# Another order for the seven products of a unit, with the PSUM banks and VectorE's recombination to match

**Profiler page.** How to read it: one execution, slowest core, us unless ns; L and a number is a source line. 1 busy time by engine, 2 the same in 40 slices (tenths; PEclk the granted TensorE clock), 3 DMA queues, 4 the chain that set the end, 5 groups by cost and what they waited for, 6 DMA issues and landing times.

```text
span 662.4 us, 11700 instructions
## 1 busy us (share of the span) xinstructions
PE 604.0 (91%) x4332; PEld 496.6 (75%) x4332; DVE 521.9 (79%) x1005; ACT 366.9 (55%) x682; POOL 324.2 (49%) x348
## 2 busy tenths in 40 slices
PE   8688699999999999998999997789799998998998
PEld 6555477666788778877777785689688887887896
DVE  6999999999999999999994038874845757646645
ACT  4799677678887787767766346343231332331320
POOL 0045163367695544545455557644645545645431
PEclk8897799999999999999999999899999999998999
DMA  8999562332134212332411042300010110101003
GB/s 283 363 396 353 188 215 62 113 130 72 50 112 150 84 58 78 97 108 93 128 41 37 21 142 77 128 1 0 33 64 32 66 33 1 63 1 33 1 0 143
DMA packets 29975, 67.07 MB, mean 101 GB/s; under 512 B 2784, under 2 KB 7392, under 8 KB 29792
## 3 DMA queue, kind: packets, MB, share of 16 engines
q1 hardware_dynamic: 29776, 66.27, 29.9%
q10 hardware_dynamic: 144, 0.07, 0.0%
HBM read 52.69 MB, written 13.63 MB: 100 GB/s over the span
## 4 chain that ended last, share of the span: by engine, by line
DVE 59%; PE 21%; POOL 9%; issue 8%; ACT 2%; ACTq 0%; DVEq 0%; POOLq 0%
DVE top L981 25%; DVE work L989 23%; POOL q_sum L605 5%; PE ps L1428 3%; PE ps L1430 2%; PE ps L1429 2%; PE ps L1447 2%; PE ps L1449 2%; POOL g_lo L621 2%; PE ps L1448 2%; DVE o_sb L1090 2%; DVE q_lo L1051 1%; POOL m_sb L612 1%; DVE wo_lo L1059 1%; PE ps L1292 1%
## 5 line engine op out<-in xcount | busy, mean ns | idle before, releaser
L981 DVE MAX8 top<-work 128x8 f32<-128x576 f32 x210 | 147.1, 737 | 0.0
L1428 PE MATMUL ps<-y_hi,q_hi 128*128 128x256 f32 (+1 forms) x336 | 101.4, 302 | 8.6 <-DVE g_f L1080 4.1
L989 DVE MATCH_REPLACE8 work<-top,work 128x576 f32<-128x576 f32 x140 | 102.3, 733 | 0.0
L1429 PE MATMUL ps<-y_lo,q_hi 128*128 128x256 f32 (+1 forms) x336 | 100.0, 298 | 0.0
L1430 PE MATMUL ps<-y_hi,q_lo 128*128 128x256 f32 (+1 forms) x336 | 99.9, 297 | 0.0
L905 ACT ACTIVATE m_sb<-ps 128x256 f32<-128x256 f32 (+1 forms) x72 | 27.2, 406 | 106.2 <-PE ps L1430 106.2
L612 POOL TENSOR_TENSOR m_sb<-m_sb 128x256 f32<-128x256 f32 (+1 forms) x24 | 24.3, 1011 | 105.4 <-ACT m_sb L905 105.4
L1428 PEld LDWEIGHTS ps<-y_hi,q_hi 128*128 128x128 f32 x336 | 64.4, 192 | 12.2 <-ACT m_sb L905 5.5
L684 ACT ACTIVATE p_sb<-s_sb,ends 128x576 f32<-128x576 f32 x72 | 55.4, 781 | 24.6 <-POOL span L505 24.4
L502 POOL TENSOR_SCALAR ends<-top 128x4 f32<-128x4 f32 x36 | 7.1, 198 | 123.8 <-DVE top L981 108.8
L1253 PE MATMUL ps<-win_hi,xT_parts 128*128 128x512 f32 x144 | 60.5, 420 | 5.6 <-issue 3.2
(11 more groups left out here) (128 smaller groups left out, 1611.6 us busy)
## 6 DMA issues: line engine op xcount, KB each, us to landing
v_sb<-in_v SPq DMA_DIRECT2D x36, 320.0 KB, 2.9
s_dram<-keep_sb SPq DMA_DIRECT2D x16, 576.0 KB, 5.6
s_sb<-s_dram SPq DMA_DIRECT2D x16, 576.0 KB, 3.9
k_sb<-in_kT SPq DMA_DIRECT2D x23, 288.0 KB, 3.2
w_raw<-in_w_ab SPq DMA_DIRECT2D x12, 512.0 KB, 3.6
win_raw<-in_w_in SPq DMA_DIRECT2D x4, 1024.0 KB, 8.2
wout_raw<-in_w_out SPq DMA_DIRECT2D x4, 1024.0 KB, 9.7
wo_sum<-in_w_o SPq DMA_DIRECT2D x12, 256.0 KB, 3.6
```

Of the source, the lines that this page charges most:

```text
L981: largest = nc.vector.max(top32[:, pair.par, c, 8 * r:8 * r + 8], work[:, c, :] if r else s_sb[:, pair.slot, c, :])
L989: nc.vector.match_replace(work[:, c, :], top32[:, pair.par, c, 8 * r:8 * r + 8], work[:, c, :] if r else s_sb[:, pair.slot, c, :], -3.0e38)\
L1428: nc.tensor.matmul(place, w_hi, t_hi, start=opens and k == 0, stop=False, skip_group_check=True)
L1429: nc.tensor.matmul(place, w_hi, t_lo, start=False, stop=False, skip_group_check=True)
```

**Timings so far.**

| | before |
|---|---|
| time, median of 3 runs | 664.28 us (663.48 to 664.33) |
| profiled execution, its own time | 664.36 us |
| profiled execution, span | 662.4 us |
| mean granted TensorE clock | 0.974 |
| TensorE matmul busy | 604.0 us (91%) |
| VectorE busy | 521.9 us (79%) |
| ScalarE (ACT) busy | 366.9 us (55%) |
| GpSimd (POOL) busy | 324.2 us (49%) |

**Task.**

```python
def _moe2_ref(x, w_a, w_b, w_out) -> np.ndarray:   # x is 1152 x 512, w_a and w_b 512 x 1536, w_out 1536 x 512
    a = x @ w_a
    b = x @ w_b
    return (a * b @ w_out).astype(np.float32)
```

**Patch.** The products of a unit are issued in the order 3, 2, 7, 1, 5, 4, 6 instead of 3, 2, 1, 5, 4, 6, 7. The bank that was the third of a unit goes to W and the fourth to X. VectorE's six operations of a mix do the half that needs product 7 first (W, Y, Z, then the multiply) and the half that needs product 6 last. The waits on banks and products follow. No operation is added or taken away.

```diff
--- before.py
+++ after.py
@@ -40,7 +40,7 @@
 UNITS = [(0, 0), (1, 0), (2, 0), (0, 1), (1, 1), (2, 1), (3, 0), (3, 1)]
 UNITS += [(f, cb) for f in range(4, FC2 - 2) for cb in range(2)]
 UNITS += [(FC2 - 2, 0), (FC2 - 1, 0), (FC2 - 2, 1), (FC2 - 1, 1)]
-M_ORDER = (3, 2, 1, 5, 4, 6, 7)
+M_ORDER = (3, 2, 7, 1, 5, 4, 6)
 Q_SLOT = {1: 0, 3: 1, 4: 2, 6: 3, 7: 4, 2: 5, 5: 6}
 SUM_ORDER = ((2, 1, 5, 6, 7), (5, 2, 1, 6, 7))
 PART_ORDER = ((3, 2, 1, 5, 4, 6, 7), (3, 5, 2, 1, 4, 6, 7))
@@ -309,7 +309,7 @@
 
         def banks(u):
 
-            return {name: (4 * u + n) % 6 for n, name in enumerate("YZXW")}
+            return {name: (4 * u + n) % 6 for n, name in enumerate("YZWX")}
 
         def half(cb, n):
             return slice(n * N_OF[cb], (n + 1) * N_OF[cb])
@@ -897,8 +897,8 @@
 
             def keep_products(u):
                 n = N_OF[UNITS[u][1]]
-                for at, (name, place) in enumerate((("Y", 2), ("Z", 1), ("X", 0))):
-                    act.wait_ge(product_done, 7 * u + at + 1)
+                for name, place, product in (("Y", 2, 3), ("Z", 1, 2), ("X", 0, 1)):
+                    act.wait_ge(product_done, 7 * u + M_ORDER.index(product) + 1)
                     if u >= 2:
                         act.wait_ge(mixed, 6 * (u - 2) + 6)
                         act.wait_ge(differed, 2 * (u - 2) + 2)
@@ -1063,21 +1063,23 @@
                 bank = banks(u)
                 y_out, z_out, x_out, w_out_ = (ps[:, bank[name], 0:n] for name in "YZXW")
                 c11, c22 = m_sb[:, u % 2, 0, 0:n], m_sb[:, u % 2, 2, 0:n]
+                dve.wait_ge(product_done, 7 * u + 3)
+                dve.wait_ge(differed, 2 * u + 2)
+                nc.vector.tensor_tensor(c11, w_out_, c11, ALU.add).then_inc(mixed, 1)
                 dve.wait_ge(product_done, 7 * u + 5)
-                dve.wait_ge(differed, 2 * u + 2)
-                nc.vector.tensor_tensor(c11, z_out, c11, ALU.add).then_inc(mixed, 1)
                 dve.wait_ge(mixed, 6 * u + 1)
                 nc.vector.tensor_tensor(c11, c11, y_out, ALU.subtract).then_inc(mixed, 1)
                 dve.wait_ge(product_done, 7 * u + 6)
-                nc.vector.tensor_tensor(c22, x_out, c22, ALU.add).then_inc(mixed, 1)
+                dve.wait_ge(mixed, 6 * u + 2)
+                nc.vector.tensor_tensor(c11, z_out, c11, ALU.add).then_inc(mixed, 1)
                 dve.wait_ge(mixed, 6 * u + 3)
                 if u >= 2:
                     dve.wait_ge(g2lo_done, u - 1)
+                nc.vector.tensor_tensor(g_f[:, u % 2, 0:n], y_out, c11, ALU.mult).then_inc(mixed, 1)
+                dve.wait_ge(product_done, 7 * u + 7)
+                nc.vector.tensor_tensor(c22, x_out, c22, ALU.add).then_inc(mixed, 1)
+                dve.wait_ge(mixed, 6 * u + 5)
                 nc.vector.tensor_tensor(g_f[:, u % 2, n:2 * n], z_out, c22, ALU.mult).then_inc(mixed, 1)
-                dve.wait_ge(product_done, 7 * u + 7)
-                nc.vector.tensor_tensor(c11, w_out_, c11, ALU.add).then_inc(mixed, 1)
-                dve.wait_ge(mixed, 6 * u + 5)
-                nc.vector.tensor_tensor(g_f[:, u % 2, 0:n], y_out, c11, ALU.mult).then_inc(mixed, 1)
 
             def add_out(g, t):
                 n = O_ORDER.index((g, t))
@@ -1412,13 +1414,13 @@
                 if f == 0:
                     pe.wait_ge(ylo_done[cb], PART_ORDER[cb].index(m) + 1)
                 if m == 3 and u >= 2:
-                    pe.wait_ge(mixed, 6 * (u - 2) + 3)
+                    pe.wait_ge(mixed, 6 * (u - 2) + 1)
                 if m == 2 and u >= 2:
                     pe.wait_ge(mixed, 6 * (u - 2) + 5)
+                if m == 7 and u:
+                    pe.wait_ge(mixed, 6 * (u - 1) + 4)
                 if m == 1 and u:
                     pe.wait_ge(mixed, 6 * (u - 1) + 6)
-                if m == 7 and u:
-                    pe.wait_ge(mixed, 6 * (u - 1) + 4)
                 if m in (5, 4, 6):
                     pe.wait_ge(kept_out, 3 * u + (5, 4, 6).index(m) + 1)
                 opens = m in (3, 2, 1, 7)
```

**After the run.** The kernel now needs 1.3% more time.

| | before | changed |
|---|---|---|
| time, median | 664.31 us (663.48 to 664.40, 4 runs) | 672.59 us (671.93 to 673.06, 4 runs) |
| ratio | 1 | 1.0127, 95% interval 1.0109 to 1.0144 |
| profiled execution, span | 662.4 us | 671.1 us |
| mean granted TensorE clock | 0.974 | 0.977 |
| TensorE matmul busy | 604.0 us | 604.9 us |

The change makes the kernel slower by 8.3 us. TensorE does the same work; it waits longer. The forecast was 669.7 us, with a range of 665.5 to 672.5 us: the direction was right, the size too small.

A forecast was written before the change was run, and what follows sets the result against it. The prediction took a chain through GpSimd's nine sums of weights to end last, beside a nearly full TensorE. It summed 664.3 + 6.3 + 0.5 - 1.4 = 669.7 us, range 665.5 to 672.5 us.

The forecast's parts named there:

- Late kept X: In 320 column units, product 7 ahead of product 1 delays GpSimd's second difference, low part and weight sums: nine times 0.7, +6.3 us.
- The mix grows by 0.1 us: VectorE's mix has one more step depending on the step before, about 0.1 us, on the chain in some five units: +0.5 us.
- Product 7 needs the bank after the fourth step of a mix: In the first units product 1 waited 4.1 us, twice; product 7 can run about 0.7 us earlier each time: -1.4 us.
- The waits of product 5 for kept Y: TensorE's 3.2 us of waits, which the order could relieve, come from ACT held by late weight sums; nothing was counted.
- The way to the other side: Unseen chain slack absorbs the 0.7 us, and 3.2 and 1.4 us of waits go: 659.7 us; faster by over 0.2%: chance 0.11.
- the chain: From about 455 us: kept product, GpSimd's differences, low part, sums of weights, their split, VectorE's additions freeing an output bank.

**Why the prediction was right in direction and too small in size.**

The changed order costs 8.3 us (664.31 to 672.59, ratio 1.0127, interval 1.0109 to 1.0144). The main cause is the exchange of products 7 and 1: product 1 ends one product later, and with it kept X, which is ACT's copy of it in `m_sb`, and for which GpSimd's second difference waits in each 320 column unit. In those units the sums of the weights for a coming block stand right behind it in GpSimd's queue, and through ACT's and VectorE's splits they hold up TensorE. With that one delay put into the kernel before, in the wide (320 column) units alone, the kernel took 668.88 us beside 663.87: +5.0 us. With only these two products exchanged back in the changed kernel it took 666.69 us: 5.9 us less. The rest is mainly VectorE's longer mix, the term that the prediction sized too small.

The prediction added up one cost of kept X, one of the mix and one gain in the first units. Step by step:

- **Late kept X delays the second difference by 0.7 us, nine times, +6.3 us: right, and a little high.** In the changed kernel's trace it is 0.73 us in a wide unit, and eight of the nine sums are late by it; between the first and the second sum nothing is lost (10.39 us before, 10.37 after). Eight times 0.73 is 5.8 us.
- **The mix grows by 0.1 us, in five units, +0.5 us: the term that was mis-sized.** The steps of a 256 column mix start over 2.29 us instead of 2.03, since four of its steps now wait for the one before, not three, and three of the waits follow one another on the same copy. That is 0.26 us a mix. Counted over the trace it is about 2.4 us: three first units 0.8 us, where VectorE is busy almost without a break, four blocks with five outputs 1.0 us, the end 0.6 us. Three of the four blocks and the end are shown: with VectorE's fourth and fifth step exchanged in the changed kernel (669.19 us) these blocks took 20.76 us instead of 21.02, and the end 52.8 instead of 53.4. The fourth block, from the 2nd to the 3rd sum, can't be told apart from a lower clock: it took 23.54 us, and 23.64 in the kernel with the old mix and kept X late in the wide units. With product 1 third again but VectorE's new order kept, the kernel took 666.69 us, 2.3 us above the 664.39 beside it, but its traced execution had the 0.8 us of lower clock ahead of the units as well.
- **Product 7 needs the bank after the fourth step of a mix, where product 1 had needed the last, and so runs 0.7 us earlier in two of the first units, -1.4 us: this did not come.** Product 7 does start about 0.5 us earlier there, once the later start of that stage is taken off (429.86 us against 429.55, where the stage runs 0.83 us late). But what the rest of the stage waits for is kept X, and product 1 now stands behind product 7: kept X came at 432.55 us instead of 431.24, 0.48 us later when the 0.83 us are taken off. ACT's split of the tokens' sums stands behind it in ACT's queue, and VectorE's behind that. The wait went from product 1 to product 7, and grew from 4.1 to 5.3 us. From the start to the first of the nine sums (456.8 us before, 459.0 us after) the changed kernel lost 2.14 us: 0.83 of lower clock, 0.73 of kept X, and 0.6, which is the longer mix less some 0.2 us of gain; only the 0.6 comes from the trace, as what is left over; its division is an estimate. I had counted the engine that waits, not the product that others wait for.
- **The waits of product 5 for kept Y, 3.2 us, would not go: right.** 2.3 us are left in the changed kernel's trace; they come from ACT being held by the sums of weights, which are themselves later.
- **Clock.** The 0.83 us ahead of the first unit are no work of the change: 407 to 421 us ran at a mean granted clock of 0.88 before and 0.76 after. In both, 416 to 418 us has 0.50, the lower of TensorE's two levels (1.2 GHz); after the change, 414 to 416 us has it too, where the kernel before had 0.94. The kernel in the old order with kept X late in the wide units had 0.76 there as well, and four kernels with the new order of products had 0.88. No run here was made to set that clock.

The sum with the measured sizes is 5.8 + 2.4 - 0.2 + 0.8 = 8.8 us, against 8.7 us between the two spans. It agrees better than its terms deserve: the lower clock from 480 to 487 us in the changed kernel has no term of its own and stands within the 5.8 and the 2.4. The way to the other side, that the chain has slack in which the 0.7 us vanish, was wrong for the wide units: with kept X late there alone each of the six blocks from the 3rd to the 9th sum grew by 0.71 to 0.74 us.

The prediction took the chain for a fixed row of durations, and there it was lucky rather than right. With kept X late by one product in all units, the kernel before took 663.14 us beside 664.39, as fast as it was, though each wide unit's sums were 0.73 us late. In the narrow units the same delay opens a gap of 0.20 us between GpSimd's differences; VectorE's splits, which stand on the same chain, start in it and take 0.41 and 1.23 us instead of 0.96 and 2.03. With kept X late in the narrow (256 column) units only, the kernel took 657.36 us beside 663.87, 6.5 us less, of which some 5.2 us lie where that delay acts and the rest in earlier stages and the clock. The changed order did not get it: TensorE does product 7 and product 1 while ACT is held, so all three kept copies follow one another at once, and GpSimd's differences too. With kept X held back in the narrow units of the changed kernel as well, it took 660.97 us, less than before the change. A part of the answer to "why slower" is thus that the new order delays kept X in those units where that costs, and not in those where it pays.

That the chain runs through the sums was tested by taking them off it, with GpSimd's sums ahead of the differences. The old order then took 640.12 us and the changed one 644.57, so the distance fell from 8.3 to 4.4 us by the medians, and to 3.4 us between the traced executions. With product 1 third and VectorE's new order it took 639.99 us; all that was left of the distance goes with product 7 ahead of product 1, too. Which of GpSimd's and VectorE's places carries it was not tried.

**What to carry to other kernels.**

When a list of products is reordered, ask for each result who waits for it on the other engines, not only which wait the reordering relieves: here one product put ahead of another delayed the copy on which eight blocks of weights hung. Look at what stands behind a late wait in the same queue; moving GpSimd's sums out from behind it was worth 24 us (663.87 to 640.12 us), three times what the order cost. And before a duration is read as the price of an operation, compare it over all its instances: one that takes 0.41 us here and 0.96 there is a collision, and a small delay elsewhere can be worth more than the work it delays.

**What the runs showed of the hardware that was not expected.**

VectorE's splits, with both inputs in SBUF, took two to three times as long beside GpSimd's work: 128x256 in 0.41 or 0.96 us, 128x512 in 0.68, 1.22 or 2.03 us (0.96 and 2.03 us in the kernel before, 0.41 and 0.68 us with kept X held back in the narrow units of the changed one). In the kernel before the longest one ran from 556.95 to 558.98 us, while GpSimd's low part ran from 556.70 to 558.43: it ended about 0.55 us after it, as if it had not begun before. It goes the other way, too: GpSimd's first difference took 0.72 us alone and 1.50 us when it was issued beside VectorE's large split (a block in which that split began at 533.74 us and ran 1.49 us, the difference at 534.32). VectorE's mix of 128x256, with one input in PSUM, kept its 0.40 to 0.43 us in all of this. The Trainium skill, "SBUF — State Buffer", section "Who interferes with whom", says that a VectorE instruction with two inputs in SBUF and a GpSimd instruction that reads SBUF exclude each other, and that the second to be issued waits for the first to finish. These rows agree with it, in both directions, and with its "Issue order, not op shape, decides who blocks": a gap of 0.20 us in GpSimd's queue decided over 1.3 us of VectorE's.

Steps on VectorE that wait for the result of the step before started 0.45 to 0.52 us after it, those that do not 0.34 us, at durations of 0.41 to 0.42 us for 128x256 (the mixes at 560 us before and 566 us after the change). Why two of the changed mix's steps have 0.52 and not 0.45 us is open.
